# Maximum tiles of the next pair one unit later in each attention step

### What is the reference?

```python
q_assign = np.argmax(np.einsum('bhsd,hcd->bhsc', q_n, c_n), axis=-1)
k_assign = np.argmax(np.einsum('bhsd,hcd->bhsc', k_n, c_n), axis=-1)
mask = q_assign[:, :, :, None] == k_assign[:, :, None, :]
scores = scale * np.matmul(q, k.transpose(0, 1, 3, 2))
scores = np.where(mask, scores, -1000000000.0)
scores = scores - np.max(scores, axis=-1, keepdims=True)
attn = np.exp(scores)
attn = attn / (np.sum(attn, axis=-1, keepdims=True) + 1e-09)
return np.matmul(attn, v).astype(np.float32)
...
x = _moe_ref(x=x, **moe_kwargs)
return _moe2_ref(x=x, **moe2_kwargs)
```

### Which lines change?

The 24 maximum tiles move from units 0 to 7 to units 1 to 8, on TensorE and on VectorE. The join of the maxima with its transpose and copy moves from unit 8 to unit 9; the two one-hot transposes and their copies move from units 8 and 9 to units 9 and 10. The rest keeps its place.

```diff
@@ TensorE, for each unit u of a step
                         for part in range(2):
                             if i is not None:
                                 scores(n, part)
-                            if m is not None and u <= 7:
-                                max_tile(m, 3 * u + part)
-                            if m is not None and u == 8 and part == 1:
+                            if m is not None and 1 <= u <= 8:
+                                max_tile(m, 3 * (u - 1) + part)
+                            if m is not None and u == 9 and part == 1:
                                 m_item(m, r is not None)
...
                             elif u == 6:
                                 nat_item(r)
-                            elif u == 9:
+                            elif u == 10:
                                 oh_item(r, 1)
-                        if m is not None and u <= 7:
-                            max_tile(m, 3 * u + 2)
+                        if m is not None and 1 <= u <= 8:
+                            max_tile(m, 3 * (u - 1) + 2)
...
-                        if r is not None and u == 8:
+                        if r is not None and u == 9:
                             oh_item(r, 0)
@@ VectorE, for each unit u of a step
-                            if m is not None and u <= 7:
-                                max_part(m, 3 * u + j)
-                        if m is not None and u == 8:
+                            if m is not None and 1 <= u <= 8:
+                                max_part(m, 3 * (u - 1) + j)
+                        if m is not None and u == 9:
                             max_join(m)
                             evac_m(m)
                         if r is not None:
-                            if u in (8, 9):
-                                evac_oh(r, u - 8)
+                            if u in (9, 10):
+                                evac_oh(r, u - 9)
```

### Where does the old version spend its time?

One profiled execution on the slowest core, in us unless ns is written; L12 is line 12 of the kernel. 1 busy time (PEld: TensorE's weight loads), 2 busy tenths in 40 slices (PEclk: granted clock), 3 DMA queues, 4 the chain that ended last, 5 costly groups with the idle time before them and its releaser, 6 DMA issues. The chain is left out here.

```text
span 735.8 us, 8392 instructions
## 1 busy us (share of the span) xinstructions
PE 615.3 (84%) x2885; PEld 397.9 (54%) x2885; DVE 503.1 (68%) x777; ACT 359.6 (49%) x644; POOL 151.0 (21%) x90
## 2 busy tenths in 40 slices
PE   2468988888979879779769999999999999878745
PEld 1235454444535444334348888788888888733211
DVE  2475767676685767666549999999999999842002
ACT  4125544454555545346546666666657666421002
POOL 2015545464656545430000000000000000000000
PEclk9988989898998989899979999999999999999987
DMA  8998675573829182502056778776456755165984
GB/s 190 204 254 273 140 229 135 186 191 123 225 70 265 38 259 67 178 0 115 0 229 237 281 289 304 261 266 249 172 199 218 274 214 183 57 229 199 387 328 171
DMA packets 75881, 145.14 MB, mean 197 GB/s; under 512 B 31968, under 2 KB 42304, under 8 KB 69696
## 3 DMA queue, kind: packets, MB, share of 16 engines
q1 hardware_dynamic: 75840, 144.62, 61.2%
HBM read 101.81 MB, written 19.92 MB: 165 GB/s over the span
## 5 line engine op out<-in xcount | busy, mean ns | idle before, releaser
L629 ACT ACTIVATE pr<-bank 128x384 f32<-128x384 f32 x192 | 89.2, 489 | 155.6 <-PE bank L534 154.2
L751 DVE TENSOR_REDUCE pmax<-bank 128x1 f32<-128x384 f32 x192 | 103.8, 554 | 74.2 <-PE bank L511 73.5
L971 PE MATMUL bank<-xhl,wr 128*128 128x512 f32 x576 | 141.0, 395 | 8.6 <-DMA wr<-w_kept_dram 8.6
L971 PEld LDWEIGHTS bank<-xhl,wr 128*128 128x128 f32 x576 | 109.9, 191 | 32.7 <-DMA wr<-w_kept_dram 9.4
L982 PE MATMUL bank<-wr,gh 128*128 128x512 f32 x384 | 118.3, 389 | 0.0
L511 PE MATMUL bank<-ops 128*128 128x384 f32 x192 | 80.1, 425 | 42.9 <-DVE pmax L751 34.8
L534 PE MATMUL bank<-ops 128*128 128x384 f32 x384 | 107.8, 380 | 2.1 <-DMA ops<-mrow 2.1
L422 POOL TENSOR_TENSOR psm<-pr,psm 128x768 f32<-128x768 f32 x52 | 96.0, 1847 | 50.8 <-ACT pr L629 49.8
L534 PEld LDWEIGHTS bank<-ops 128*128 128x128 f32 x384 | 67.2, 200 | 63.0 <-issue 51.8
L548 PE MATMUL bank<-pr,vn 128*64 128x384 f32 x384 | 91.8, 560 | 4.0 <-ACT ou L635 4.0
L982 PEld LDWEIGHTS bank<-wr,gh 128*128 128x128 f32 x384 | 72.1, 188 | 14.9
(11 more groups left out here) (155 smaller groups left out, 692.1 us busy)
## 6 DMA issues: line engine op xcount, KB each, us to landing
wr<-w_kept_dram SPq DMA_DIRECT2D x48, 1024.0 KB, 4.8
w_kept_dram<-wsplit SPq DMA_DIRECT2D x32, 512.0 KB, 4.4
wea<-in_moe_w_dram SPq DMA_DIRECT2D x32, 512.0 KB, 6.0
wec<-in_moe_w_dram SPq DMA_DIRECT2D x24, 512.0 KB, 8.6
ops<-hi SPq DMA_DIRECT2D x48, 192.0 KB, 4.7
wraw<-in_moe_w_in_dram SPq DMA_DIRECT2D x16, 256.0 KB, 5.2
wraw<-in_moe_w_out_dram SPq DMA_DIRECT2D x16, 256.0 KB, 4.8
web<-in_moe_w_dram SPq DMA_DIRECT2D x8, 512.0 KB, 10.1
```

The costliest lines, as they stand in the source:

```text
L629: act.activation(pr[:, n % PR, head, :], sbank[e % SR][:, 0:HALF], ACT.Exp, scale=SCALE).then_inc(exp_done, 1)
L751: dve.tensor_reduce(pmax[:, idx // 2, idx % 2:idx % 2 + 1], mbank[n % 2][:, 0:HALF], AX.X, ALU.max).then_inc(mx_taken, 1)
L971: last = pe.matmul(hbank[n % HB][:, :], wr[:, n % WR, 0, w_, kd * P:(kd + 1) * P], xhl[:, c, x_, kd, :], start=(i_ == 0), stop=(i_ == len( ...
```

### How long did it take before?

| | |
|---|---|
| time, median of 3 runs (lowest to highest) | 735.25 us (733.26 to 739.94) |
| profiled execution, its own time and span | 737.64 us, 735.8 us |
| TensorE matmul busy, share of the span | 615.3 us, 84% |
| VectorE busy | 503.1 us, 68% |
| ScalarE busy | 359.6 us, 49% |
| GpSimd busy | 151.0 us, 21% |
| maximum tiles on TensorE (L511), busy | 80.1 us, 192 matmuls |
| idle before them | 42.9 us, of it 34.8 us until VectorE's pmax (L751) |
| mean granted TensorE clock | 0.941 of full speed |

### Did it help?

Slower: a run takes 0.74% more time than it did.

The changed kernel takes 741.88 us (median of 8 runs, 740.88 to 743.63) against 736.00 us for the kernel before on the same chip (8 runs, 733.26 to 739.94). The ratio is 1.0074, 95% interval 1.0046 to 1.0102: it is slower by about 5.5 us (the medians lie 5.9 us apart). The profiled execution took 741.8 us with a span of 740.0 us.

A forecast was written before the change was run, and what follows sets the result against it. It took VectorE's late work at the hand-over as the bound: 0.6 us less a step, about 4 us over six steps, with some 2 us lost at the last pair and about regained by start and clock; 731 us, range 717 to 742.

The forecast's parts named there:

- At the last pair VectorE's own sums stand ahead of the tiles of unit 8, some 2 us more.: Last pair's step, unit 8: tiles queue behind VectorE's sums, costing some 2 us more.
- The start was to give that back: Kernel start: raw transposes overlap the first one-hot landing; with a higher clock after shorter stalls, regains about 2 us.
- A gain of 0.6 us a step at the hand-overs: Hand-overs between attention steps: 3.5 us of stall in place of 4.1 us, over six steps about 4 us.
- The 0.78 us on the join: Unit 8: the wait on negm ahead of the join's transpose, 0.78 us, expected to go.
- 1.4 and 2.1 us: Hand-over stalls behind the late second one-hot copy: 1.4 us at unit 0's raw transposes, 2.1 us at unit 1's first tile.
- VectorE's late work as the bound: Hand-over: third maximum tile of unit 0 waits 3.32 us while VectorE does splits and normalisation of units 9 to 11.
- the 740 to 743 us expected if that work alone set the step: Forecast for the run with the second one-hot copy put ahead: step stays 40.9 us if VectorE's total work sets it.
- Within 1%: Whole kernel: time within 1% of the kernel before, chance 0.42.
- faster by over 1%: Whole kernel: over 1% faster than the kernel before, chance 0.38.
- slower by over 1%: Whole kernel: over 1% slower than the kernel before, chance 0.20.

### Why was the prediction wrong?

**The main cause.** The change made the kernel slower by 0.74% because it put the last pair's tiles of unit 8 behind VectorE's sums. In the last pair's step the sums go to VectorE from unit 8 on, each ahead of that unit's reductions in the queue. The third tile of unit 8 waited 1.86 us and the transpose of the joined maxima 1.66 us, where one wait of 1.70 us had been, and from 334.00 to 343.80 us the granted clock was 0.51. From unit 8 of that step to the end of the attention it took 41.44 us instead of 35.27 us, 6.17 us more, which covers the whole loss (about 5.5 us). With the two sums queued behind the reductions and the join, and nothing else altered, that stretch took 34.23 us and the kernel 733.67 us; with the sums on GpSimd it took 34.22 us and the kernel 735.47 us. With the last pair's tiles moved alone, the kernel before lost 0.41%, about 3 us, and that stretch took 39.24 us. This is not all that the change costs: with the second one-hot copy put back ahead of the split and the normalisation, and the last pair left as slow (41.45 us), the kernel took 736.44 us, so the late copy kept about 5 us from it as well. Both remedies together were not run, and their gains need not add up.

Point by point:

- **The step that failed: "At the last pair VectorE's own sums stand ahead of the tiles of unit 8, some 2 us more."** The mechanism was named and rightly placed, and its size was a third of the truth: 6.17 us. The forecast's 2 us has room for the waits alone. These grew by 1.82 us (1.86 + 1.66 - 1.70), near the forecast. The three moved tiles add their own matmuls, 0.34 + 0.34 + 0.44 = 1.12 us. The rest is the lower clock: five groups of the same work grew by 3.24 us together (scores of unit 9 from 0.96 to 1.65 us, of unit 10 from 0.98 to 1.65, products with v from 0.87 to 1.55 twice, the sums matmul from 0.81 to 1.33). The parts sum to 6.18 us; what else grew, about 0.5 us, is balanced by neighbouring matmuls that overlap more. In the kernel with the last pair moved alone, nearly the same waits cost 3.97 us, as the clock was at its lower level for a shorter time. The Trainium skill states, in "PSUM — Partial Sum Buffer", section "Engine vs sequencer instructions", that VectorE's queue is strictly first in, first out; the trace agrees: the sum waited 2.21 us for its exponentials, and reductions whose tiles were ready waited with it.
- **The start was to give that back, with the shorter stalls' clock.** It did not. The raw transposes did overlap the first one-hot landing (the wait fell from 4.90 to 3.23 us), but the first exponential started at 58.06 instead of 57.06 us (57.83 to 58.53 us in the four kernels with all tiles moved, 56.51 and 57.06 us in the two with the start of before). At the hand-over the granted clock rose only from 0.52 to 0.64 (178 to 185 us).
- **A gain of 0.6 us a step at the hand-overs, about 4 us in all: not there in the traces.** The 0.78 us on the join went as forecast. The two new waits were 2.28 and 2.05 us, where 1.4 and 2.1 us had been expected, so 4.33 us replaced 4.10 us. The step stayed at 40.90 us against 40.96 us. The first wait was mis-sized: the forecast had the split and both slowed operations of the normalisation ahead of the second one-hot copy, as they were (1.03, 2.13 and 2.05 us), but gave its 1.4 us without a working; the copy ended 2.22 us after TensorE was free for the transposes. In whole times a part of the gain may be there: without the last pair's loss (sums behind the reductions) the moved schedule took 0.38% less than the kernel before, about 2.8 us, of which the stretch from unit 8 on makes 1.0.
- **VectorE's late work as the bound: right, as far as the traces show.** With the second one-hot copy put ahead, both waits vanished and a wait of 3.90 us for the same late work took their place, one step at 40.67 us; but the kernel's 736.44 us is less than the 740 to 743 us expected if that work alone set the step. Moving TensorE's request by a unit had hidden little, most likely because VectorE's work between two groups of tiles stayed the same and its speed hangs on GpSimd. At the hand-overs, beside GpSimd's sums, the normalisation's second operation takes 2.13 us; in the last pair's step before, with GpSimd idle, the same operation took 0.56 us. The Trainium skill, "SBUF — State Buffer", section "SBUF: two separate sides", says that the two engines share a port pair, which a VectorE operation with two inputs in SBUF needs too, and which the one that starts first holds for a whole instruction while the other blocks; the durations agree with it.
- **The chances.** "Within 1%" had the largest chance and held; but faster by over 1% was given nearly twice the chance of slower by over 1%, on a gain of 0.6 us a step that was smaller than the errors of its own terms.

### What carries over to other kernels?

When work is moved within a repeated step, go through the first and the last repetition by themselves: there another engine may own a job, and its place in the queue decides. An instruction that waits for a late input should stand behind those whose inputs are ready; here turning that order round took about 8 us off without removing any work. And price a new TensorE wait with the clock that may follow it, from a stretch of the same trace at the lower level.

### What did the runs show that was not expected?

A wait of 1.70 us left the granted clock at 1.00 (before, 334.00 to 344.60 us), while 1.86 us and a second wait of 1.66 us, close by, left it at 0.51 for 9.8 us; in the kernel with the last pair moved alone, nearly the same waits (1.86 and 1.69 us) left it at 0.89 over 15.8 us from unit 8 on (325.8 to 341.6 us), where the changed kernel had 0.68 (328.8 to 344.6 us): there it was at the lower level from about 334.2 to 337.6 us only (0.52). The Trainium skill, "TensorE: Matmul & The Clock Gate", section "What's actually happening", lists two states, 1.2 and 2.4 GHz; the 0.51 and the 1.00 here agree, and 0.89 and 0.68 are means over both. What makes the same waits cost more in one run than in another was not tried.

With the sums behind the tiles the moved schedule is faster than the kernel before (ratio 0.9962, at most 0.9992), and its stretch from unit 8 on is 1.04 us shorter than before (34.23 against 35.27 us). Whether the rest of that gain comes from the hand-overs is open.
